# Moving the low-rank token update of a fused attention and MLP kernel into the loop over pairs

### What is the reference?

```python
# q, k, v: (8, 8, 576, 64)
out = attention in chunks of 64 tokens, inside each head          # (8, 576, 512)
h = relu(out @ w_in); u, v = h[..., :512], h[..., 512:]
v_n = (v - mean(v)) / sqrt(var(v) + 1e-6)
v_s = einsum('ts,bsd->btd', w_spatial, v_n) + b_spatial[None, :, None]
y = (u * v_s) @ w_out                                             # (8, 576, 512)
# second block; U is (576, 32), V is (32, 576): the low-rank token update
z = y.transpose(0, 2, 1) @ U                                      # (8, 512, 32)
u2 = y + (z @ V).transpose(0, 2, 1)
ch = relu(u2 @ w_ch1) @ w_ch2                                     # 512 -> 2048 -> 512
return u2 + ch
```

### What does the change do?

- y stays in SBUF in `yk` (9 tiles, on the storage of `uT`). The stores to x2 and both reloads are gone; `u_d` and `ut_d` are still stored.
- In the loop each y tile is split from `yk` and its part of z is made two y tiles later, in PSUM bank 3; y uses three banks.
- `lr` (z times V, added into `yk`) and `turn_u` (the transpose) of pair i stand tile by tile before the v products of pair i+1, in banks 4 and 5 to 6. The u products follow all the v products; the four left to the next iteration before (`U`) are gone. The first u evacuation waits for the stores of `yk` and of the transposes, since `uT` has their storage.
- The tail has the low-rank stage of the last pair alone. The token blocks of batch 0 are loaded and split, and the first weight blocks made, during its spatial products; z of the last tile, `lr` and `turn_u` are woven with the products of quad 0.
- Smaller: `v_in` has two buffers for three, the channel weights have other storage, and the second channel weights are split in part inside the second channel stage.

```diff
-PROJECTIONS = [s for s in v_steps() if s[0] in ("v", "u_ahead")] + [("u_ahead", k) for k in range(UA, NU)]
-U = [("u", k) for k in range(UA, NU)]
+ORDER = [0, 1, 2, 3, 8, 4, 5, 6, 7]
+SHARED = ORDER.index(T - 1)
...
-Y = [("y", 0), ("gate", NS - 1)] + [("y", t) for t in range(1, T)]
+SPATIAL.append(("gate", NS - 1))
+Y = [("y", 0), ("y", 1)] + [s for n in range(2, T) for s in (("z", n - 2), ("y", n))] + [("z", T - 2)]
+
+def low_and_v_steps():
+    out = []
+    for k in range(T):
+        split, norm, v = [[s for s in tick_steps(k, False, True) if s[0] == stage] for stage in ("split", "norm", "v")]
+        out += split + norm + ([("turn_u", k - 1)] if k else []) + [("lr", k)] + v
+        if k == 0:
+            out.append(("z", T - 1))
+    out += [("turn_u", T - 1)] + tick_steps(T, False, True) + [("u", 0)] + tick_steps(T + 1, False, True) + [("u_relu", 0)]
+    for k in range(1, NU):
+        out += [("u", k), ("u_relu", k)]
+    return out
+
 def pair_steps():
-    return U + spread(SPATIAL + Y, attention_groups()) + v_steps()
+    return spread(SPATIAL + Y, attention_groups()) + low_and_v_steps()
...
 def tail_steps():
-    spatial = SPATIAL + [("gate", NS - 1)]
-    y = [("y_last", n) for n in range(T)]
-    with_y = low_slots(18, 27)
-    for at, prep in ((8, ("cw", 1)), (5, ("cw", 0)), (3, ("ub", 0))):
-        with_y.insert(at, [prep])
-    after = low_slots(27, NT + 8)
-    after.insert(14, [("cw", 3)])
-    after.insert(9, [("cw", 2)])
-    return U + [("rem", 0)] + spread(spatial, low_slots(0, 18)) + spread(y, with_y) + [s for slot in after for s in slot]
+    first = [("t_sum", T1), ("t_sum", T3), ("ub", X11), ("t_sum", T2), ("ub", X21), ("t_sum", T4), ("ub", X22), ("ub", T1),
+             ("w_sum", 0), ("ub", T3), ("ub", T2), ("cw", 0), ("ub", T4)]
+    y = [("y", 0), ("w_sum", 1), ("y", 1), ("z", 0), ("y", 2), ("z", 1), ("cw", 1), ("y", 3), ("z", 2), ("w_sum", 2), ("y", 4), ("z", 3),
+         ("y", 5), ("z", 4), ("cw", 2), ("y", 6), ("z", 5), ("lr", 0), ("y", 7), ("z", 6), ("turn_u", 0), ("lr", 1),
+         ("y", 8), ("z", 7), ("turn_u", 1), ("lr", 2)]
+    quad = [("p", 1), ("z", 8), ("turn_u", 2), ("lr", 3), ("s", 1), ("p", 2), ("turn_u", 3), ("c", 11), ("p", 6), ("lr", 4), ("s", 2),
+            ("p", 4), ("turn_u", 4), ("lr", 5), ("p", 7), ("turn_u", 5), ("s", 3), ("lr", 6), ("p", 5), ("c", 21), ("c", 22),
+            ("turn_u", 6), ("lr", 7), ("p", 3), ("c", 12), ("turn_u", 7), ("lr", 8)]
+    return spread(SPATIAL, first) + y + quad
...
 # sync: loads and stores
-            def load_zx(N):
-                ...
-            def load_xg(M):
-                ...
+            def store_u(i, n):
+                sp.wait_ge(u_added, T * i + n + 1)
+                sp.dma_start(u_d[i, ORDER[n]], yk[:, n]).then_inc(u_stored, 16)
+            def store_ut(i, n):
+                sp.wait_ge(ut_copied, T * i + n + 1)
+                sp.dma_start(ut_d[i, :, :, n * P:(n + 1) * P].rearrange("c p n -> p c n"), stage(i, n)).then_inc(ut_stored[n % 3], 16)
...
 # scalar: evacuations
-                        nc.scalar.copy(y_sb[:, t % 3], ps[:, y_bank(t)]).then_inc(y_copied, 1)
+                        nc.scalar.copy(yk[:, a], ps[:, y_bank(a)]).then_inc(y_copied, 1)
...
+                            nc.scalar.copy(zy_h[:, s], yk[:, a]).then_inc(zy_hi, 1)
...
+                        if k == 0 and i is not None:
+                            act.wait_ge(u_stored, 16 * T * m)
+                            for r in range(3):
+                                act.wait_ge(ut_stored[r], 16 * (T // 3) * m)
...
 # vector
+                            nc.vector.tensor_tensor(zy_l[:], yk[:, a], zy_h[:, s], ALU.subtract).then_inc(zy_lo, 1)
...
-                        dve.wait_ge(xg_landed[a % 6], 16 * (a // 6 + 1))
-                        dve.wait_ge(lr_done, a + 1)
-                        nc.vector.tensor_tensor(xg[:, a % 6], ps[:, 4], xg[:, a % 6], ALU.add).then_inc(u_added, 1)
+                        dve.wait_ge(lr_done, T * i + a + 1)
+                        nc.vector.tensor_tensor(yk[:, a], ps[:, 4 if m is not None else 7], yk[:, a], ALU.add).then_inc(u_added, 1)
```

More of the change, by code:

```diff
@@ L69, in attention_groups, with first_steps @@
     return [g for g in groups if g]
-def with_u(ticks):
+def first_steps():
     out, k = [], 0
-    for tick in ticks:
+    for tick in [tick_steps(k, True, True) for k in range(T + 5)]:
         out += tick
@@ L78, in with_u @@
         if last >= GT - 1:
-            more = UA - k if last == T - 1 else 1
-            out += [("u_ahead", k + n) for n in range(more)]
+            more = NU - k if last == T - 1 else 1
+            for n in range(more):
+                out += [("u", k + n), ("u_relu", k + n)]
             k += more
     return out
-def v_steps():
-    return with_u([tick_steps(k, False, True) for k in range(T + 2)])
 def spread(products, others):
@@ L110 @@
 V_SPLIT, U_SPLIT, WS_SPLIT, WO_SPLIT = 2, 4, 7, 9
-PROJECTIONS = [s for s in v_steps() if s[0] in ("v", "u_ahead")] + [("u_ahead", k) for k in range(UA, NU)]
-U = [("u", k) for k in range(UA, NU)]
+ORDER = [0, 1, 2, 3, 8, 4, 5, 6, 7]
+SHARED = ORDER.index(T - 1)
+LAST_V = ("v", T - 1)
+IN_FIRST = [s for s in first_steps() if s[0] in ("v", "u") and s != LAST_V]
+IN_REST = [("v", t) for t in range(T - 1)] + [("u", k) for k in range(NU)]
+Z_BANK = 3
 SPATIAL = []
@@ L167, in ub_ops, with c2_late, projection_bank, y_bank @@
         return []
-    plan = {4: [X11, X21], 5: [X22, T1], 6: [T3, T2], 7: [T4]} if b == 0 else {1: [X11, X21], 2: [X22, T1], 3: [T3], 4: [T2], 5: [T4]}
+    plan = {3: [X22], 4: [T1, T3], 6: [T2, T4], 7: [X11, X21]} if b == 0 else {1: [X11, X21], 2: [X22, T1], 3: [T3], 4: [T2], 5: [T4]}
     return plan.get(q, [])
+C2_EARLY = 7
 def c2_chunks(n):
[L173 to L182, removed]
+    return {QUADS - 4: [0, 1], QUADS - 3: [2, 3], QUADS - 2: [4, 5], QUADS - 1: [6]}.get(n, [])
+def c2_late(n):
+    return [n + 3] if C2_EARLY <= n + 3 < FC else []
+def projection_bank(first, step, k):
+    return 7 if (step, k) == LAST_V else (IN_FIRST if first else IN_REST).index((step, k)) % 4
+def y_bank(n):
+    return n % 3
 def column(t):
@@ L290, in program @@
[L290 to L295, removed]
+        w7 = end["ub1"]
+        w26 = w7 + quad_bytes
+        quad_at = [w01, w01 + quad_bytes] + [w26 + n * quad_bytes for n in range(5)] + [w7]
@@ new lines, in program @@
+        c1w = [put(f"c1w{q}", [P, 7, 2, 2, P], F32R, quad_at[q]) for q in range(NQ)]
+        c1w_raw = [put(f"c1w_raw{q}", [P, 7, 2, 2, P], F32, quad_at[q]) for q in range(NQ)]
+        assert end["ustage_last"] <= end["c1w7"]
+        assert end["ub0"] <= end["wi_l"] and place["c1w7"] >= place["zy_h"] and place["c1w2"] >= place["ws_h"] and end["c1w2"] <= end["ws_l"]
+        sn = put("sn", [P, 4, HB], F32, w26 + 5 * quad_bytes)
+        cst = put("cst", [P, 3, 2, 2, HB], F32, end["sn"])
+        assert place["sn"] >= place["qk_in"] and end["cst"] <= end["lu"]
@@ new lines, in program @@
+        ur0 = put("ur0", [P, KC, 2, HB], F32, place["sn"])
+        c1a = put("c1a", [P, 2, KC, 2, P], F32, end["ur0"])
+        assert end["c1a"] <= end["pt_sb"]
+        c1b = put("c1b", [P, 2, KC, 2, P], F32, place["ub1"])
+        assert end["c1b"] <= end["gt"] and end["c1b"] <= place["ub1"] + 2 * 4 * 2 * 2 * HB
+        c2a = put("c2a", [P, C2_EARLY, 2, DM], F32R, place["ub0"])
+        c2a_raw = put("c2a_raw", [P, C2_EARLY, 2, DM], F32, place["ub0"])
+        c2b = put("c2b", [P, FC - C2_EARLY, 2, DM], F32R, w01)
@@ L317, in program @@
         qk_landed = [sem(f"qk_landed{n}") for n in range(2)]
-        v_landed = [sem(f"v_landed{n}") for n in range(3)]
+        v_landed = [sem(f"v_landed{n}") for n in range(2)]
         names = """ident_zero ident_ready half_ready pe_waited sp_waited rem_zero weights_rounded weights_ready
@@ L421, in load_ur @@
-            def load_ur(b):
-                last = 9 * (b // 2) + (4 if b % 2 == 0 else 8)
-                for r in range(3):
-                    sp.wait_ge(ut_stored[r], 16 * ((last - r) // 3 + 1))
-                if b:
-                    sp.wait_ge(ub_ready, 7 * b)
-                src = ut_d[:, :, b * S:(b + 1) * S].rearrange("c p (j n) -> p c j n", j=2)
-                sp.dma_start(ur[:], src).then_inc(ur_landed, 16)
-            sp.wait_ge(x_lo, T * PAIRS)
             sp.dma_start(lu_raw[:], u_lr).then_inc(lr_landed, 16)
@@ new lines, in store_ut, with store_pair @@
+            def store_ut(i, n):
+                sp.wait_ge(ut_copied, T * i + n + 1)
+                sp.dma_start(ut_d[i, :, :, n * P:(n + 1) * P].rearrange("c p n -> p c n"), stage(i, n)).then_inc(ut_stored[n % 3], 16)
+            def store_pair(i):
+                for n in range(T):
+                    store_u(i, n)
+                    if n:
+                        store_ut(i, n - 1)
+                store_ut(i, T - 1)
+            with sp.Fori(0, PAIRS - 1) as i:
+                load_qk(i + 1, 0)
+                load_qk(i + 1, 1)
```

(223 more changed lines are left out.)

599 lines of the change are left out of this document (215 added, 384 removed).

### Where does the old version spend its time?

How to read it: one execution, slowest core, us unless ns; L and a number is a source line. 1 busy time by engine, 2 the same in 40 slices (tenths; PEclk the granted TensorE clock), 3 DMA queues, 4 the chain that set the end, 5 groups by cost and what they waited for, 6 DMA issues and landing times.

```text
span 1428.3 us, 23677 instructions
## 1 busy us (share of the span) xinstructions
PE 1331.1 (93%) x9456; PEld 1190.7 (83%) x9456; DVE 666.1 (47%) x1142; ACT 453.3 (32%) x888; POOL 187.2 (13%) x185
## 2 busy tenths in 40 slices
PE   6999999999999984748899999999799999999999
PEld 5899889889989863528899999999788888888887
DVE  7958247534924653735444443443423333233332
ACT  4533333323333442424323322332322222222221
POOL 3312101211211212402301110110000000000000
PEclk9999999999999997868999999999999999999999
DMA  8123303311320585886333333233645444344430
GB/s 301 53 78 113 107 2 105 104 60 39 120 78 0 180 271 174 277 236 196 144 118 133 139 144 133 110 140 136 237 164 175 149 148 147 118 147 148 173 122 30
DMA packets 111242, 194.54 MB, mean 136 GB/s; under 512 B 7200, under 2 KB 33952, under 8 KB 110880
## 3 DMA queue, kind: packets, MB, share of 16 engines
q1 hardware_dynamic: 108256, 183.58, 38.0%
q0 software_dynamic: 2880, 9.44, 1.7%
HBM read 117.49 MB, written 75.50 MB: 135 GB/s over the span
## 4 chain that ended last, share of the span: by engine, by line
PE 84%; DMA 8%; DVE 3%; issue 2%; ACT 1%; POOL 1%; SPq 1%; ACTq 0%; DVEq 0%; POOLq 0%
PE ps L1003 18%; PE ps L1005 17%; PE ps L1004 17%; PE ps L1192 8%; PE ps L1194 8%; PE ps L1193 8%; DMA u_d<-xg 4%; PE ps L1044 3%; PE ps L1020 2%; PE ps L1030 1%; DMA ur<-ut_d 1%; DMA zx_raw<-x 1%; DMA c2b_raw<-in_w_c 1%; DMA c2a_raw<-in_w_c 1%; DMA ut_d<-ustage 1%
## 5 line engine op out<-in xcount | busy, mean ns | idle before, releaser
L1192 PE MATMUL ps<-ub,c1w 128*128 128x288 f32 x896 | 269.5, 301 | 14.7 <-ACT sn L776 10.9
L1193 PE MATMUL ps<-ub,c1w 128*128 128x288 f32 x896 | 267.5, 299 | 0.0
L1194 PE MATMUL ps<-ub,c1w 128*128 128x288 f32 x896 | 266.4, 297 | 0.0
L978 DVE SCALAR_TENSOR_TENSOR hid_l<-cr,hid_h 128x512 fp32r<-128x512 f32 x144 | 99.3, 691 | 268.2 <-ACT hid_h L804 268.2
L804 ACT ACTIVATE hid_h<-cr 128x512 fp32r<-128x512 f32 x144 | 90.8, 632 | 297.8 <-PE ps L1005 297.6
L1192 PEld LDWEIGHTS ps<-ub,c1w 128*128 128x128 f32 x896 | 171.0, 191 | 16.4 <-ACT sn L776 11.6
L1194 PEld LDWEIGHTS ps<-ub,c1w 128*128 128x128 f32 x896 | 171.8, 192 | 0.0
L1193 PEld LDWEIGHTS ps<-ub,c1w 128*128 128x128 f32 x896 | 171.4, 191 | 0.0
L1003 PE MATMUL ps<-c2b,hid_h 128*128 128x512 f32 x324 | 126.0, 389 | 0.0
L1004 PE MATMUL ps<-c2b,hid_h 128*128 128x512 f32 x324 | 126.0, 389 | 0.0
L1005 PE MATMUL ps<-c2b,hid_l 128*128 128x512 f32 x324 | 126.0, 389 | 0.0
(11 more groups left out here) (143 smaller groups left out, 2551.0 us busy)
## 6 DMA issues: line engine op xcount, KB each, us to landing
c_d<-cst SPq DMA_DIRECT2D x64, 576.0 KB, 2.9
cr<-c_d SPq DMA_DIRECT2D x36, 1024.0 KB, 5.0
qk_in<-in_qkv SPq DMA_DIRECT2D x36, 512.0 KB, 3.9
v_in<-in_qkv SPq DMA_DIRECT2D x36, 256.0 KB, 3.0
x<-y_sb POOLq DMA_DIRECT2D x36, 256.0 KB, 2.3
zx_raw<-x SPq DMA_DIRECT2D x36, 256.0 KB, 3.7
xg<-x SPq DMA_DIRECT2D x36, 256.0 KB, 3.3
u_d<-xg SPq DMA_DIRECT2D x36, 256.0 KB, 3.6
```

The costliest lines, as they stand in the source:

```text
L978: nc.vector.scalar_tensor_tensor(out=hid_l[:, n % 3], in0=cr[:, c % 3, n % 4], scalar=0.0, in1=hid_h[:, n % 3], op0=ALU.max, op1=ALU.subtr ...
L1192: nc.tensor.matmul(o, wh, xh, start=not onto and k == 0, stop=False, skip_group_check=onto)
L1193: nc.tensor.matmul(o, wh, xl, start=False, stop=False, skip_group_check=onto)
L1194: made = nc.tensor.matmul(o, wl, xh, start=False, stop=k == 1, skip_group_check=onto)
```

### How long did it take before?

| | |
|---|---|
| time, median of 3 (lowest to highest) | 1429.17 us (1427.45 to 1436.56) |
| the profiled execution: its own time, its span | 1429.98 us, 1428.3 us |
| TensorE matmuls busy | 1331.1 us, 93% of the span, 9456 matmuls |
| VectorE, ScalarE, GpSimd busy | 666.1, 453.3, 187.2 us |
| DMA | 194.54 MB; `x` stores, `zx_raw` and `xg` loads 36 x 256 KB each |
| mean granted TensorE clock | 0.97 |

### What did the forecast say?

TensorE was taken to bound the kernel except in the tail, where it waits on the low-rank stage. Sum: 1429 - 66.7 idle + 12 staying - 11 slow clock + 6 new waits - 2 weights = 1367 us, range 1350 to 1390.

### Faster or slower?

New time over old: 0.9654, so faster.

| | before | after |
|---|---|---|
| time, median (lowest to highest) | 1429.45 us (1427.45 to 1436.56) | 1381.35 us (1380.17 to 1383.39) |
| ratio, with its 95% interval | | 0.9654 (0.9624 to 0.9684) |
| span of the profiled execution | 1428.3 us | 1381.6 us |
| DMA | 194.54 MB | 166.18 MB |
| mean granted TensorE clock | 0.97 | 0.99 |

What follows compares the result with a forecast made beforehand.

Steps and rivals of the forecast that it cites:

- The tail: From 480 to 720 us TensorE idles 66.7 us, mostly on low-rank waits; about 12 us of it was expected to stay.
- the slow clock: In the tail, low-rank products take 512 ns against 389; with z products, transposes and the rest, 11 us gained.
- The products moved for nothing saved: z, low rank and transposes of three pairs cost in the loop what they cost at full clock in the tail.
- New waits in the loop: In the loop, y tiles, their splits and attention share ScalarE: 2 us a pair allowed, 6 us lost in all.
- The second-stage weights: Making the second-stage weights earlier may give 2 us.
- The strongest way to the other side: Loop: queues on ScalarE and VectorE stall TensorE some 20 us a pair, tail keeps half its idle; about 1440 us; slower 0.02.

### Why was the prediction nearly right, and 14 us too low?

1367 us was predicted, 1350 to 1390 as the range, and 1381.35 us measured. The main cause is shown: the low-rank stage of three of the four pairs (27 tiles of 128 tokens) was taken out of a tail where it held TensorE up, into a loop where it costs little beyond its own products. With these 27 tiles left out of the kernel before, the time fell by 74 us; with them left out of the kernel after, by 41 us. Moving them is worth the difference, some 33 us. Another 28 us came from the last pair's own tail, which no longer reloads y and has the token block of batch 0 ready, and 12 us from the last 8 of the 64 quads (the steps of the first channel product); some 20 us went to new waits ahead of the loop and between quads.

- **The tail.** The prediction took 66.7 us of idle time, left 12 of it, and added 11 for the slow clock: 65.7 us. The stretch from the last pair's first spatial product to the end of quad 7 fell from 234.1 to 133.8 us; 34.4 us of that are products that moved away, so 65.9 us were saved. By the traces 52.5 us of them are idle time of TensorE (67.4 us before, 14.9 after), where 54.7 was forecast, and 13.4 us are products that took less time, where 11 was (75 us of the stretch had the granted clock at 1.2 GHz before, 14 us after). That the idle time belonged to the chain of reload, split, product and store was right. What limited the chain was left open there. The trace shows one link above the others: 25 reloads of a tile waited for the landing of a store issued just before them in the same stream, and such landings are 50.5 us of the chain that ended last in 180 us of tail. With a quarter of the bytes in three of the four transfers 10.3 us of them were left and the kernel took 24 us less; with the stores issued by GpSimd none were left and it took 20 us less. Splitting the token block at a later place took 7 us off, which lies within the 10 us by which executions of the kernel before differ.
- **The products moved for nothing saved.** It said they would cost in the loop what they cost at full clock. They did: 34.4 us of the loop's 44.5.
- **New waits in the loop.** 6 us were allowed; 7.0 us of waits for the low-rank steps stand in the trace (22 short ones, the longest 0.6 us), and about 2 us of slow clock, which came with a wait ahead of the loop. The size was about right, but the reason was not: it took a v tile for "about 6 us of products", which is what the durations of its matmuls add up to. The timeline of after shows one v tile of the loop (start, duration):

```profile
193.73 0.39 PE L1230 MATMUL ps<-z_sb,lv 128*128 128x512 f32 x1
193.96 0.40 PE L1064 MATMUL ps<-wi_h,xT 128*128 128x512 f32 x1
194.19 0.40 PE L1065 MATMUL ps<-wi_l,xT 128*128 128x512 f32 x1
...
196.49 0.39 PE L1066 MATMUL ps<-wi_h,xT 128*128 128x512 f32 x1
197.05 0.66 PE L1238 MATMUL ps<-ident,yk 128*128 128x128 f32 x4 [0.17 <-DVE yk L949]
```

  Each lasts 0.39 us but they start 0.23 us apart, so the twelve v products take 2.8 us and a tile with its low-rank product and transposes 3.5 us. VectorE was busy for 5.6 of the 7.9 us of two such tiles (from 192.3 us), so that it had about 1.2 us to spare in a tile and not 3, and the transposes did wait for its add, 0.25 us a time.
- **The step that failed: the sum looked at the low-rank stage alone.** Two changes of order elsewhere in the change cost 20 us and had no term; the sum put them at nothing. The first is in the steps before the loop. All remaining u products and their evacuations now stand ahead of the split of the last v tiles. ScalarE in after (start, duration, line):

```profile
91.24 0.38 ACT L697 ACTIVATE uT<-ps 128x256 f32<-128x256 f32 x1 [1.53 <-PE ps L1066]
...
91.68 0.62 ACT L678 CAST vg_h<-v_sb 128x512 fp32r<-128x512 f32 x1
93.52 0.62 ACT L680 CAST stack<-v_sb 64x512 fp32r<-64x512 f32 x1 [1.22 <-DVE v_sb L900]
94.15 0.61 ACT L681 CAST stack<-v_sb 64x512 fp32r<-64x512 f32 x1
```

  It starts on tile 7's split only after the last u evacuation, tile 8's behind it, and the first spatial product waits 5.1 us, to 96.3 us. The second is in the queue of the transfers: the load of the next token block was issued before the wait for a quad's blocks, and is now behind that wait and the store, a quad later. ScalarE then waits in order, with quad evacuations behind it:

```profile
712.58 1.25 ACT L780 CAST ub<-ur 128x576 fp32r<-128x576 f32 x2 [2.84 <-DMA ur<-ut_d]
```

  and TensorE stops for about 2 us once per 8 quads. As the quads go by, eight of them take 44.8 us before and 47.1 us after, and quads 8 to 55 cost 15.5 us more. With both orders put right and nothing else changed the kernel took 1358.6 us, 23 us less than after; the first spatial product started at 91.1 us, and quads 8 to 55 went from 284.6 back to 269.7 us.
- **The second-stage weights.** 2 us of gain were allowed for their change; the last 8 quads lost 12.9 us. Before, ScalarE stood for those weights with quad evacuations behind it (its waits from 985 to 1035 us):

```profile
ACT c2b L796 <- DMA c2b_raw<-in_w_c: 7.4, 1, 7.4
ACT c2a L796 <- DMA c2a_raw<-in_w_c: 6.2, 1, 6.2
```

  and in after no wait over 0.6 us is left on TensorE there before the switch to the second product. That the spread-out splits did it is read from the trace and was not tried by itself.

The misses add up: +4 in the loop, +5 before it, +15.5 in the quads, -10.9 at their end, +1.6 behind them are 15 us, and the predicted sum was 14 us too low. That the time fell inside the range is in part luck: 26 us of cost had no term or too small a one, and without the 10.9 us that the last quads gave beyond their term it would have been about 1392 us. The strongest way to the other side, 20 us of stalls a pair, did not come: the low-rank steps waited 2.3 us a pair, and 14.9 of the tail's 67.4 us of idle time were left.

### What carries over to other kernels?

A stage whose every tile makes a round trip through device memory is best hung on a stage that keeps TensorE full anyway: what it then costs is its products, read as start-to-start times, plus a few tenths of a us where an engine's slack is short. When a diff moves one stage, list every instruction stream whose order it changes and ask of each wait what now stands behind it; here two places of order far from the low-rank work gave back a third of the gain. Where one stream issues both loads and stores, look for a load whose buffer is freed by the store just before it: here that made a tile take about 4 us, of which 3.7 were a store's landing. And a single long wait is no measure of what its removal brings: with one wait of 19.4 us taken apart the kernel took 7 us less, no more than its own spread.

### What did the runs show of the hardware?

- A busy share of TensorE near 1 is no measure of slack. A 128x512 product shows 389 ns and starts 0.23 us after the one before at the 2.4 GHz level; the 1728 of the second channel product take 391.9 us, 0.227 each. The Trainium skill ("Perfetto Trace Analysis", Tensor Engine Instruction) says that the end of a matmul in the profile is estimated and not observed; the durations above, 1.7 times the distance of the starts, fit that. The Trainium skill ("TensorE: Matmul & The Clock Gate", Wait — 56ns, not 53.3ns?) gives 215.7 ns start to start for 512 columns, matmuls back to back at the higher clock. The trace lies 5% above it.
- Where TensorE waited more it was also granted less clock. Before, it was idle for 62.6 of the 180 us between the last pair's first spatial product and the first quad, and the granted clock was at 1.2 GHz for 68 us of them; after, it was idle for 7.1 of 71 us, and 7 us were at 1.2 GHz. In the single wait of 5.1 us in after, from 91.2 to 96.3 us, the level fell to 1.2 GHz at 93.9 us and stayed there for 6.8 us; the 2 us stops between quads 8 and 55 left it at 2.4 GHz, but for one stretch of 3.4 us.
- The stores moved to another issuing engine gave 20 us with the same bytes and the same DMA engines. The Trainium skill ("DMA: Bandwidth & Descriptors", Issuing engines are not separate DMA queues) says that this saves only the time to issue. Here more was saved: with loads and stores in one instruction stream, that stream waited 46.1 us for stores to land, with the stores in another 21.1 us. The transfers also went through another queue in larger packets, and no run tells what that gave.
